# A feed-forward pair of layers on one core: seven half products for every other chunk pair of stage 1, and a token norm on four columns

## What was changed

In the eleven full tiles of stage 1, four of the eight chunk pairs (pairs 0, 2, 4, 6) are formed by seven half products instead of by 12 whole matmuls; the other four keep the 12. Both forms add into the same eight half planes, which take all four banks of `y_psum`, so a tile's output is no longer double buffered. A new identity for the seven products is used in both stages: it multiplies three raw quadrants and four sums, with fewer left sums; the split buffers for the right side exist once instead of twice. In stage 1 the squares of the second chunk, and the first quadrant of the first, stay in PSUM, from where sums and low parts are made. Two ScalarE copies bring the planes to SBUF and GpSimd combines them. The 384-token tile of stage 1 comes first and is formed whole. A token's norm is now worked out on 128 partitions x 4 columns (four small matmuls, then root, reciprocal and Newton step on four columns) and spread to all partitions by a DMA to DRAM and one back. x has one raw buffer instead of two, and the split of `w_out2` moves to the passage between the stages. `w_out` reaches the kernel in quadrants.

```diff
+            def spread_norms(t):
+                w = width1(t)
+                sp.wait_ge(refined, 4 * (t + 1))
+                sp.dma_start(norm_row[0:w].rearrange("(p j) -> p j", j=NORM_COLS), rinv_col[0:w // NORM_COLS, :]).then_inc(row_written, 16)
+                sp.wait_ge(row_written, 16 * (t + 1))
+                sp.dma_start(rinv[:, 0:w], norm_row[0:w].partition_broadcast(P)).then_inc(row_loaded, 16)
             def store_x(t):
+                spread_norms(t)
                 sp.wait_ge(x_normalised, DC * (t + 1))
-                sp.dma_start(columns(xnT_t, t), y[:, :, 0:width(t)]).then_inc(x_stored, 16)
...
+                r, m, u = rinv_col[0:n, :], minus_half_mean[0:n, :], rms[0:n, :]
+                pool.wait_ge(rinv_done, t + 1)
                 pool.tensor_tensor(u, r, r, ALU.mult).then_inc(refined, 1)
                 pool.wait_ge(refined, 4 * t + 1)
                 pool.tensor_tensor(u, u, m, ALU.mult).then_inc(refined, 1)
                 pool.wait_ge(refined, 4 * t + 2)
-                pool.tensor_tensor(u, u, three_halves[:, 0:1].to_broadcast([P, w]), ALU.add).then_inc(refined, 1)
+                pool.tensor_tensor(u, u, three_halves[0:n, 0:1].to_broadcast([n, NORM_COLS]), ALU.add).then_inc(refined, 1)
                 pool.wait_ge(refined, 4 * t + 3)
                 pool.tensor_tensor(r, r, u, ALU.mult).then_inc(refined, 1)
-                pool.wait_ge(refined, 4 * t + 4)
+                pool.wait_ge(row_loaded, 16 * (t + 1))
                 for c in range(DC):
-                    pool.tensor_tensor(y[:, c, 0:w], y[:, c, 0:w], r, ALU.mult).then_inc(x_normalised, 1)
+                    pool.tensor_tensor(y[:, c, 0:w], y[:, c, 0:w], rinv[:, 0:w], ALU.mult).then_inc(x_normalised, 1)
...
+            def combine1(t):
+                m, n = m_copy, 3 * (t - 1)
+                pool.wait_ge(y_copied, t + 1)
+                pool.tensor_tensor(m[:, P6, :], m[:, P6, :], m[:, P1, :], ALU.add).then_inc(m_folded, 1)
+                pool.tensor_tensor(m[:, EIGHTH, :], m[:, EIGHTH, :], m[:, P5, :], ALU.add).then_inc(m_folded, 1)
+                finish_sums(n, 2, EIGHTH, x_stored, 16 * t)
...
+            def finish_sums(n, folded, last, stored, count):
+                m = m_copy
+                pool.wait_ge(m_folded, n + folded)
+                pool.tensor_tensor(m[:, P7:X + 1:X - P7, :], m[:, P7:P5 + 1:P5 - P7, :],
+                                   m[:, P6:P6 + 1, :].to_broadcast([P, 2, HALF_TILE]), ALU.add).then_inc(m_folded, 1)
+                pool.wait_ge(stored, count)
+                pool.wait_ge(m_folded, n + folded + 1)
+                pool.tensor_tensor(y_quarters[:, 1, :], m[:, X, :], m[:, P3, :], ALU.add).then_inc(y_combined, 1)
+                pool.tensor_tensor(y_quarters[:, 2, :], m[:, P7, :], m[:, P4, :], ALU.add).then_inc(y_combined, 1)
+                pool.tensor_tensor(y_quarters[:, 0:4:3, :], m[:, P1:P7 + 1, :], m[:, P2:last + 1:last - P2, :],
+                                   ALU.add).then_inc(y_combined, 1)
...
+                if not known(t, 2):
+                    combine1(t - 1)
                 rms_sums(t - 1)
+                x_low(TILE, t + 1, 1 - buf)
                 if first is not None:
-                    split_piece(first)
...
+            def m_halves():
+                act.activation(m_copy[:, 0:P4, :], m_psum[:, 0:P4, :], ACT.Copy).then_inc(front_copied, 1)
+                act.activation(m_copy[:, P4:X, :], m_psum[:, P4:X, :], ACT.Copy).then_inc(y_copied, 1)
...
+            def m_out1(t):
                 act.wait_ge(hidden_used, F1 * (t + 1))
-                if not known(t, 1):
-                    act.wait_ge(x_stored, 16 * t)
-                act.activation(y[:, :, 0:w], y_psum[:, buf, :, 0:w], ACT.Copy).then_inc(y_copied, 1)
+                act.wait_ge(x_normalised, DC * t)
...
+            def seven_pair(t, p):
+                s, n, first = F1 * t + 2 * p, seven1(t, p), known(t, 2) and p == 0
+                chunk = F1 if first else whole_count(t, 2 * p - 2) + 1 if p > 0 else whole_count(t - 1, F1 - 2) + 1
+                act.wait_ge(hidden_done, chunk)
+                act.wait_ge(hidden_hi_done, s - 1)
+                relu(t, 2 * p)
+                if not first:
+                    act.wait_ge(raw_lo1_done, 2 * n)
+                act.wait_ge(act_done, s + 1)
+                act.activation(b12_raw[:, :], act_out[:, 0, HALF_TILE:TILE], ACT.Square).then_inc(pair_squared, 1)
+                if not first:
+                    act.wait_ge(hidden_done, chunk + 1)
+                act.wait_ge(hidden_hi_done, s)
+                relu(t, 2 * p + 1)
+                act.wait_ge(act_done, s + 2)
+                act.activation(bank[(2 * p + 1) % BANKS][:, :], act_out[:, 1, :], ACT.Square).then_inc(pair_squared, 1)
+                raw_high1(s, n, first)
+                if p == 4:
+                    ss_high(t - 1)
+                sums_high1(s, n, first)
+            def whole_pair(t, p):
+                s, n = F1 * t + 2 * p, seven1(t, p - 1)
+                act.wait_ge(first_squared, n + 1)
+                act.wait_ge(pair_squared, 2 * (n + 1))
+                for k in range(2):
+                    f = 2 * p + k
+                    act.wait_ge(raw_hi1_done, 2 * n + k + 1)
+                    relu(t, f)
+                    if p == 5 and k == 1:
+                        root(t - 1, bank[1])
+                    if known(t, 2) and p < 4:
+                        act.wait_ge(hidden_used, F1)
+                    else:
+                        act.wait_ge(hidden_used, s + k - 7)
+                    square_high(t, f, (f // 4 * 2 + k) % SLOTS)
...
+            def seven_sums1(t, p):
+                s, n = F1 * t + 2 * p, seven1(t, p)
+                b11, b21, b22 = bank[2 * p % BANKS][:, 0:HALF_TILE], *[bank[(2 * p + 1) % BANKS][:, half * HALF_TILE:(half + 1) * HALF_TILE] for half in range(2)]
+                total = [right_sum[:, m, :] for m in range(4)]
+                dve.wait_ge(act_done, s + 1)
+                dve.scalar_tensor_tensor(out=b11, in0=b11, scalar=0.0, in1=act_out[:, 0, 0:HALF_TILE],
+                                         op0=ALU.max, op1=ALU.mult).then_inc(first_squared, 1)
+                dve.wait_ge(hidden_lo_done, s - 2)
+                dve.wait_ge(pair_squared, 2 * n + 1)
+                dve.wait_ge(first_squared, n + 1)
+                dve.tensor_tensor(total[T1], b12_raw[:, :], b11, ALU.subtract).then_inc(right_summed1, 1)
+                dve.wait_ge(pair_squared, 2 * n + 2)
+                dve.tensor_tensor(total[T3], b22, b12_raw[:, :], ALU.subtract).then_inc(right_summed1, 1)
+                dve.wait_ge(right_summed1, 4 * n + 1)
+                dve.tensor_tensor(total[T2], b22, total[T1], ALU.subtract).then_inc(right_summed1, 1)
+                dve.wait_ge(raw_hi1_done, 2 * n + 1)
+                dve.tensor_tensor(right_lo[:, 0, :], b11, f32(right_hi[:, 0, :]), ALU.subtract).then_inc(raw_lo1_done, 1)
+                dve.wait_ge(right_summed1, 4 * n + 3)
+                dve.tensor_tensor(total[T4], b21, total[T2], ALU.subtract).then_inc(right_summed1, 1)
+                dve.wait_ge(raw_hi1_done, 2 * n + 2)
+                dve.tensor_tensor(right_lo[:, 1:RAW, :], halves(bank[(2 * p + 1) % BANKS][:, :]), f32(right_hi[:, 1:RAW, :]),
+                                  ALU.subtract).then_inc(raw_lo1_done, 1)
...
+                    if p % 2 == 0:
+                        seven_sums1(t, p)
+                    else:
+                        square1(t, 2 * p)
+                        sums_low(s - 2)
+                        square1(t, 2 * p + 1)
+                        for f in (2 * p, 2 * p + 1):
+                            whole_low(t, f, (f // 4 * 2 + f % 2) % SLOTS)
+                    if p == 5:
+                        reciprocal(t - 1)
...
-                pe.matmul(out, ones_r[:, :], ss_split[:, 0:w], start=True, stop=True).then_inc(ss_total, 1)
...
+                for j in range(NORM_COLS):
+                    product = pe.matmul(out[0:w // NORM_COLS, 2 * j:2 * j + 2], ss_split[:, j:w:NORM_COLS], ones_r[:, 0:2],
+                                        start=True, stop=True)
+                product.then_inc(ss_total, 1)
...
+                    sp.dma_start(left_raw2[:, :, :, :, :].rearrange("p a k c d -> p (a k c d)"), w_out2).then_inc(left2_loaded, 16)
+                    load_pieces(PIECES1 + PIECES_AT_ONCE)
...
+            def seven_products(a11, a12, a22, sums, s, raw_ready, raw_count, copied, first, last, ends_all):
+                b11, b21, b22, t1, t3, t2, t4 = [[a[:, m, :] for a in (right_hi, right_lo)] for m in range(SPLIT)]
                 def add(m, left, right, opens=False):
-                    out, start, stop = m_psum[:, m, :], p == 0 and opens, p == CHUNK_PAIRS - 1
+                    out, start, stop = m_psum[:, m, :], first and opens, last and (ends_all or m in (P1, P5, P6, P7))
```

(258 more changed lines are left out.)

588 lines of the change are left out of this document (300 added, 288 removed).

## What the kernel has to compute

```python
qn = q / (norm(q, axis=tokens) + 1e-6); kn = k / (norm(k, axis=tokens) + 1e-6)    # q, k, v: 6016 x 256
a = softmax(kn.T @ qn / tau)                     # 256 x 256
x = v @ a
h = maximum(x @ w_in, 0)                         # 256 -> 2048
x = (h * h) @ w_out                              # 2048 -> 256: stage 1
xn = x / sqrt(mean(x * x, axis=-1) + 1e-6) * rms_g
out = (silu(xn @ w_gate) * (xn @ w_val)) @ w_out2    # 256 -> 1536 -> 256: stage 2
```

## Where the time went without the edit

| | before |
|---|---|
| median of 3 runs | 1144.33 us |
| profiled execution, its own time | 1143.71 us |
| its span in the profile | 1141.9 us |
| TensorE (PE) busy | 1137.9 us, 100% of the span |
| VectorE (DVE) busy | 717.7 us, 63% |
| ScalarE (ACT) busy | 588.2 us, 52% |
| GpSimd (POOL) busy | 300.2 us, 26% |
| chain that ended last | PE 100% |
| granted TensorE clock | full (2.4 GHz) in every slice |

### Profiler output for the unedited kernel

One profiled execution on the slowest core, in us unless ns is written; L12 is line 12 of the kernel. 1 busy time (PEld: TensorE's weight loads), 2 busy tenths in 40 slices (PEclk: granted clock), 3 DMA queues, 4 the chain that ended last, 5 costly groups with the idle time before them and its releaser, 6 DMA issues.

```text
span 1141.9 us, 15679 instructions
## 1 busy us (share of the span) xinstructions
PE 1137.9 (100%) x5706; PEld 980.7 (86%) x5706; DVE 717.7 (63%) x985; ACT 588.2 (52%) x858; POOL 300.2 (26%) x239
## 2 busy tenths in 40 slices
PE   9999999999999999999999999999999999999999
PEld 8888888888888888888988888888888888888898
DVE  7875656656555556555655766767666676766753
ACT  6765556565555665664644444434444344444443
POOL 0001564553342243243332121112211122111120
PEclk9999999999999999999999999999999999999999
DMA  9610022021011011011020201101011010100000
GB/s 365 269 44 1 1 79 79 1 79 38 1 38 38 1 37 37 0 33 37 1 92 1 69 1 38 37 1 37 0 37 37 0 37 0 37 32 0 19 1 33
DMA packets 21265, 48.10 MB, mean 42 GB/s; under 512 B 1888, under 2 KB 3936, under 8 KB 20832
## 3 DMA queue, kind: packets, MB, share of 16 engines
q1 hardware_dynamic: 20640, 46.93, 11.5%
q10 hardware_dynamic: 576, 0.52, 0.1%
HBM read 35.13 MB, written 12.32 MB: 42 GB/s over the span
## 4 chain that ended last, share of the span: by engine, by line
PE 100%; ACT 0%; issue 0%; POOL 0%; ACTq 0%; POOLq 0%
PE bank L878 19%; PE bank L879 19%; PE bank L880 19%; PE y_psum L878 8%; PE y_psum L880 8%; PE y_psum L879 8%; PE y_psum L1037 4%; PE y_psum L1036 4%; PE y_psum L1035 4%; PE bank L885 4%; PE bank L890 0%; PE y_psum L1005 0%; ACT y L604 0%; PE bank L934 0%; PE bank L932 0%; PE y_psum L911 0%
## 5 line engine op out<-in xcount | busy, mean ns | idle before, releaser
L747 DVE SCALAR_TENSOR_TENSOR bank<-bank,act_out 128x512 f32<-128x512 f32 (+1 forms) x192 | 131.3, 684 | 198.4 <-ACT act_out L511 198.4
L511 ACT ACTIVATE act_out<-bank 128x512 f32<-128x512 f32 (+1 forms) x192 | 112.7, 587 | 172.0 <-PE bank L880 167.1
L880 PE MATMUL y_psum<-hidden_hi,wo_lo 128*128 128x512 f32 (+1 forms) x432 | 165.1, 382 | 0.0
L878 PE MATMUL y_psum<-hidden_hi,wo_hi 128*128 128x512 f32 (+1 forms) x432 | 165.1, 382 | 0.0
L879 PE MATMUL y_psum<-hidden_lo,wo_hi 128*128 128x512 f32 (+1 forms) x432 | 165.0, 382 | 0.0
L832 DVE TENSOR_TENSOR right_raw<-bank,act_out 128x512 f32<-128x512 f32 x120 | 82.9, 691 | 106.2 <-PE bank L880 93.0
L879 PE MATMUL bank<-x_lo,w_hi 128*128 128x512 f32 (+1 forms) x384 | 147.6, 385 | 0.0
L880 PE MATMUL bank<-x_hi,w_lo 128*128 128x512 f32 (+1 forms) x384 | 147.6, 384 | 0.0
L878 PE MATMUL bank<-x_hi,w_hi 128*128 128x512 f32 (+1 forms) x384 | 147.6, 384 | 0.0
L361 POOL TENSOR_TENSOR x_lo<-x_raw,x_hi 128x512 fp32r<-128x512 f32 (+1 forms) x48 | 65.7, 1390 | 300.0 <-ACT x_hi L481 300.0
L751 DVE TENSOR_TENSOR hidden_lo<-bank,hidden_hi 128x512 fp32r<-128x512 f32 (+1 forms) x192 | 130.7, 681 | 8.0 <-DVE bank L747 0.4
(11 more groups left out here) (136 smaller groups left out, 2194.0 us busy)
## 6 DMA issues: line engine op xcount, KB each, us to landing
x_raw<-vT SPq DMA_DIRECT2D x11, 512.0 KB, 4.8
normalised_x<-y SPq DMA_DIRECT2D x11, 512.0 KB, 3.0
x_raw<-normalised_x SPq DMA_DIRECT2D x11, 512.0 KB, 4.0
outT<-y SPq DMA_DIRECT2D x11, 512.0 KB, 3.0
qk_raw<-q SPq DMA_DIRECT2D x9, 512.0 KB, 8.8
qk_raw<-k SPq DMA_DIRECT2D x9, 512.0 KB, 9.8
win_raw<-w_in SPq DMA_DIRECT2D x4, 512.0 KB, 10.8
qk_raw<-w_out SPq DMA_DIRECT2D x2, 1024.0 KB, 12.4
```

The costliest lines, as they stand in the source:

```text
L511: act.activation(act_out[:, f % 2, 0:w], bank[f % BANKS][:, 0:w], ACT.Relu).then_inc(act_done, 1)
L747: dve.scalar_tensor_tensor(out=pre, in0=pre, scalar=0.0, in1=act_out[:, f % 2, 0:w], op0=ALU.max, op1=ALU.mult).then_inc(hidden_done, 1)
L878: pe.matmul(out, left[0], right[0], start=start, stop=False)
L880: return pe.matmul(out, left[1], right[0], start=False, stop=stop)
```

## Timing with the edit

The kernel needs nearly the same time, 0.17% more.

| | before | after |
|---|---|---|
| median | 1143.99 us (20 runs) | 1146.01 us (20 runs) |
| ratio | | 1.0017, 95% interval 1.0011 to 1.0022 |
| profiled execution, its own time | 1143.71 us | 1146.04 us |
| span | 1141.9 us | 1144.3 us |
| PE busy | 1137.9 us | 1138.1 us |

The change makes the kernel slower by about 2 us, where 6 us less was forecast: the 95% interval of the ratio lies above 1. In the trace of the kernel before, stage 1 starts at 58.6 us and its last down product at 578.7 us, not at 75 and 660 us. The page of the kernel after, parts 1 and 2, shows the same picture as before: PE full from end to end at the full clock.

What follows compares the result with a forecast made beforehand. TensorE was taken to bound the kernel: 1144.3 us - 8.8 (pairs) + 2 (square sums) = 1137.5, with small waits 1138.0 us, range 1134.5 to 1144.5; faster by over 0.2% had chance 0.76.

Steps and rivals of the forecast that it cites:

- TensorE bounds the kernel: Whole kernel: TensorE busy 1137.9 of 1141.9 us at full clock, other engines have slack; only its matmul stream and waits count.
- a pair saves only 0.20 us: Stage 1 chunk pairs: 21 half matmuls take 2.52 us instead of 2.72; 44 pairs save 8.8 us.
- each tiny product costs 0.1 us: Each tile's square sum: four tiny matmuls at 0.1 us replace one of 0.227; 11 tiles give back about 2 us.
- the chain at a tile's start: Stage 1 tile start: 18 us of work before the square sum, TensorE there at 18.6; fits or costs tenths a tile.
- GpSimd's combination: In the chain at a tile's start: four to five units of 1.3 to 1.6 us, about 7 us.
- The strongest way to slower: Stage 1 chain 1.5 us late, waits in eleven tiles and at buffers, about 16 us: 1153 us; slower by over 0.2%: 0.12.
- the passages cost 1 us once: Passage between the stages: late pieces of w_out2 cost 1 us once.

## Afterwards

### Why the prediction was wrong

The main cause of the outcome is the price of the square sum, the one product with ones in each tile that adds up a token's squares, in its new form. Four matmuls of two columns, each with its own weights taken from every fourth column, hold TensorE for 0.73 us and delay the next matmul by 0.08 us, where one matmul of 512 columns took 0.23 us. Over twelve sums that is 7 us, and 7.5 us with what the matmuls just behind them lose. With the sum alone put back to the wide matmul the kernel took 1138.1 us against 1146.01 us as changed and 1144 us before.

Point by point:

- That TensorE bounds the kernel and that only its stream and its waits count: right. It was busy for 1138.1 of 1144.3 us after, at the full clock, and the trace lists no wait of TensorE inside the tiles for the work that the change took off or put on other engines.
- That a pair saves only 0.20 us although it does an eighth less arithmetic, 8.8 us in all: right in kind, a tenth too large. With the wide sum back a tile took 43.03 us against 43.75, so a pair saved 0.18 us and the 44 pairs 7.9 us. The missing part is 0.02 us that the ups behind a run of half matmuls take longer. The kernel before shows it already: in stage 2, 12 ups behind such a run took 2.74 us and not 2.72.
- That each tiny product costs 0.1 us, the four about 2 us over the kernel: this step failed, and with it the forecast. The 0.1 us was assumed, and the term left out how the weights are read; it also counted 11 sums where there are twelve. The trace of the kernel before had a row near it, four one-column matmuls in the attention part at 0.11 us each, but with weights from neighbouring columns. Here a product cost 0.18 us, the mean of the four, plus 0.08 us behind the group: 0.81 us a sum in place of 0.23, which is 7 us over the kernel. With the same four products reading neighbouring columns the weight load fell from 319 to 190 ns, the group to 0.36 us and the kernel to 1142.19 us: 0.09 us a product, close to what was assumed, so the stride was the larger part of what the estimate lacked. Even then it left out the 0.10 us by which the first long matmul behind the group is late. The Trainium skill, SBUF — State Buffer, section Door 1: The DMA port swizzle, says that SBUF is read in lines of 16 bytes and that each access that crosses to a new line pays a penalty. A step of four fp32 elements is a new line for every element, and the trace agrees, with 319 ns against 190. No run tried a step of two or three, so the length of the line is not shown here.
- That the chain at a tile's start (copies, GpSimd's combination, squares, sums) takes 18 us and just meets TensorE at 18.6 us: right in sum. In the tile whose square sum starts at 293.39 us the chain began with ScalarE's copy at 274.90 us and ended with GpSimd's low part at 292.40 us, after 17.5 us and 1 us ahead of TensorE. One part was off: GpSimd's combination took 5.7 us, not 7. The trace lists no wait for the chain in any tile. The strongest way to slower, a late chain in each of eleven tiles, did not happen.
- That the passages cost 1 us once: too small, and at another place. The left sums for the new pairs run on GpSimd while VectorE still splits `w_out`. Three of VectorE's low parts went from 0.69 to 1.65, 1.11 and 1.12 us, stage 1 began 0.9 us later in the span (59.55 against 58.63 us) and its first down product waited 1.5 us, 2.4 us in all. With these sums held back until the first chunk was through, stage 1 began at 58.89 us, the wait was 0.27 us and the kernel took 1144.28 us, 1.7 us less. So about 0.5 us of the 2.4 has another cause, which is not settled. The Trainium skill, SBUF — State Buffer, section Who interferes with whom, says that a VectorE instruction with two inputs in SBUF contends with a GpSimd instruction that reads SBUF, and that one with at most one input there, outside the modes that use two ports, does not. The trace agrees: the low part of `w_out`, with both inputs in SBUF, slowed from 0.69 to 1.11 us and more, and that of `w1`, whose first input is in PSUM, stayed at 0.74 to 0.75 us.

The sum as measured: 7.9 us off for the pairs, 7.5 us on for the square sums, 2.4 us on at the passage into stage 1, and 0.2 to 0.3 us on at the entry into the last, narrow tile of stage 2, where a matmul starts 0.37 us behind the one ahead of it instead of 0.17. That is 2.2 to 2.3 us on, where the spans differ by 2.4 us. Terms of some tenths were not priced one by one.

### What to carry to other kernels

On a bound TensorE, price every matmul by the distance between starts in the same surroundings: one that is shorter than its weight load is paced by the load, not by its columns, and here four of them cost more than three wide matmuls (0.81 against 0.68 us). Look at how the weights are laid out before shrinking a product; here taking neighbouring columns instead of every fourth one halved the time of the four, from 0.73 to 0.36 us. Four pairs saved 0.72 us in a tile, and one helper sum took 0.63 us of it back. Work added to GpSimd was not free where it met VectorE operations with two inputs in SBUF on the path that TensorE waited for.

### What the runs showed of the hardware

- A 128-column fp32r weight load took 188 to 190 ns from neighbouring columns and 319 ns from every fourth column. Four such loads in a row with 2-column products took 0.36 and 0.73 us of TensorE.
- The first 512-column matmul after such a group of four held TensorE for 0.31 us (0.33 with the neighbouring columns) instead of 0.23. With the dozen matmuls behind it, a strided group cost a tile 0.63 us over one wide matmul.
- Four one-column matmuls with 190 ns loads, in the attention part of the kernel before, took 0.44 us from start to start of the next.
- A 256-column matmul in a row of its kind starts every 0.120 us, one of 512 columns every 0.227 us, so halving the width saves 47%, not 50%; the 12 wide ones behind a run of 21 halves took 2.74 us instead of 2.72.
- A two-input operation on VectorE that began while GpSimd was adding from SBUF ended 0.55 us after that addition in each of three cases, and took 1.65, 1.11 and 1.12 us instead of 0.69. An addition on GpSimd that overlapped such work was slow as well: 1.62 and 1.76 us against 1.30 us for the same size elsewhere.
